# Expert stage: rectified rows turned by VectorE block transposes, low parts on GpSimd

### Which function is being tuned?

```python
def _moe2_ref(x, w_gate, w_output_gate, w1, w2):      # x: 3072 x 384, w1: 8 x 384 x 1024, w2: 8 x 1024 x 384
    logits = x @ w_gate
    e_idx = np.argmax(logits, axis=1)
    ...
    for e in range(E):
        mask = e_idx == e
        ...
        h = np.maximum(x[mask] @ w1[e], 0.0)
        ye = h @ w2[e]
        out[mask] = gate_w[mask, None] * eom[mask, e, None] * ye

def reference(**kwargs):
    ...
    attn_out = _attn_ref(**attn_kwargs)               # a linear recurrence over 768 steps
    ...
    x = _moe_ref(x=x, **moe_kwargs)                   # (h * cos(h)) @ w_out with h = x @ w_in
    return _moe2_ref(x=x, **moe2_kwargs)
```

### What was edited?

TensorE's eight transposes of `hrow` per slot go. In their place VectorE does sixteen block transposes, each of 32 partitions x 256 elements (eight blocks of 32 x 32), from `hrow` into a new SBUF tile `hT`, held once. ScalarE makes the high parts from `hT` in place of PSUM. The low parts, two subtractions of 128 x 512 per slot, move from VectorE to GpSimd, ahead of the gather and the scatter of the same slot in its queue. VectorE scales the rows of slot s-1 at the start of slot s, ahead of its other work, where before it scaled the rows of slot s at the end.

```diff
--- before.py
+++ after.py
@@ -233,6 +233,7 @@
     hT_hi = place("hT_hi", [P, FC2, P], F32R)
     hT_lo = place("hT_lo", [P, FC2, P], F32R)
     hrow = place("hrow", [P, F2])
+    hT = place("hT", [P, FC2, 4, BLOCK])
     ys = place("ys", [P, M])
     idx_in = place("idx_in", [P, 2], U32)
     idx_out = place("idx_out", [P, 2], U32)
@@ -364,7 +365,7 @@
     sT_copied = sem("sT_copied")
     hid = sem("hid")
     relu = sem("relu")
-    hT_ps = sem("hT_ps")
+    hT_moved = sem("hT_moved")
     hT_copied = sem("hT_copied")
     ffn_done = sem("ffn_done")
     y_out = sem("y_out")
@@ -729,7 +730,17 @@
                 in_offset=bass.IndirectOffsetOnAxis(ap=idx_in[:, par:par + 1], axis=0),
                 bounds_check=NTOK - 1, oob_is_err=False).then_inc(gathered[par], 16)
 
+        def low_hidden(s, hf):
+            wait_apart(pool, pool_passed, (hT_high, 2 * s + hf + 1), (ffn_done, s))
+            some = slice(hf * 4, hf * 4 + 4)
+            nc.gpsimd.tensor_tensor(hT_lo[:, some, :].rearrange("p f t -> p (f t)"),
+                                    hT[:, some, :, :].rearrange("p f q t -> p (f q t)"),
+                                    hT_hi.bitcast(F32)[:, some, :].rearrange("p f t -> p (f t)"),
+                                    ALU.subtract).then_inc(hT_copied, 1)
+
         def slot(s, par, before):
+            low_hidden(s, 0)
+            low_hidden(s, 1)
             if not past(s, 3):
                 gather(s + 3, 1 - par)
             wait_apart(pool, pool_passed, (idx_out_ready, s + 1), (y_out, s + 1))
@@ -1083,14 +1094,14 @@
             nc.scalar.copy(sT_hi[:, :, :].rearrange("p k t -> p (k t)"), bank[0][:, 0:M]).then_inc(sT_high, 1)
 
         def high_hidden(s, hf):
-            act.wait_ge(hT_ps, 2 * s + hf + 1)
+            act.wait_ge(hT_moved, s + 1)
             wait(act, ffn_done, s)
             nc.scalar.copy(hT_hi[:, hf * 4:hf * 4 + 4, :].rearrange("p f t -> p (f t)"),
-                           bank[5 + hf][:, :]).then_inc(hT_high, 1)
+                           hT[:, hf * 4:hf * 4 + 4, :, :].rearrange("p f q t -> p (f q t)")).then_inc(hT_high, 1)
 
         def rectify(s, hf):
             act.wait_ge(hid, 2 * s + hf + 1)
-            wait(act, hT_ps, 2 * s)
+            wait(act, hT_moved, s)
 
             nc.scalar.activation(hrow[:, hf * 512:hf * 512 + 512].rearrange("p (f q) -> p f q", f=4),
                                  bank[1 + hf][:, :].rearrange("p (q f) -> p f q", f=4), ACT.Relu).then_inc(relu, 1)
@@ -1599,17 +1610,29 @@
                                     sT_hi.bitcast(F32)[:, :, :].rearrange("p k t -> p (k t)"),
                                     ALU.subtract).then_inc(sT_copied, 1)
 
+        def move_blocks(s):
+
+            dve.wait_ge(relu, 2 * s + 2)
+            wait(dve, hT_high, 2 * s)
+            wait(dve, hT_copied, 2 * s)
+            for q in range(4):
+                for b in range(4):
+                    last = nc.vector.transpose(
+                        hT[b * BLOCK:(b + 1) * BLOCK, :, q, :],
+                        hrow[q * BLOCK:(q + 1) * BLOCK, :].rearrange("p (f b t) -> p f b t", f=FC2, b=4)[:, :, b, :])
+            last.then_inc(hT_moved, 1)
+
         def slot(s, par, before):
+            if not (isinstance(s, int) and s == 0):
+                scale_rows(s - 1, 1 - par)
             if not past(s, 3):
                 indices(s + 3, 1 - par, before + 1 + par)
-            for hf in range(2):
-                dve.wait_ge(hT_high, 2 * s + hf + 1)
-                nc.vector.tensor_tensor(hT_lo[:, hf * 4:hf * 4 + 4, :].rearrange("p f t -> p (f t)"),
-                                        bank[5 + hf][:, :],
-                                        hT_hi.bitcast(F32)[:, hf * 4:hf * 4 + 4, :].rearrange("p f t -> p (f t)"),
-                                        ALU.subtract).then_inc(hT_copied, 1)
             if not past(s, 2):
                 low_rows(s + 2)
+            if not past(s, 1):
+                move_blocks(s + 1)
+
+        def scale_rows(s, par):
             wait(dve, scattered, 16 * s)
             nc.vector.tensor_copy(idx_out[:, par:par + 1], slot_dst[:, bass.ds(s, 1)]).then_inc(idx_out_ready, 1)
             dve.wait_ge(ffn_done, s + 1)
@@ -1620,7 +1643,9 @@
         low_rows(0)
         low_rows(1)
         indices(2, 0, 1)
+        move_blocks(0)
         slots(dve, slot)
+        scale_rows(NS - 1, (NS - 1) % 2)
 
 
     @block.tensor
@@ -1864,22 +1889,12 @@
                               start=(kk == 0 and m == 0), stop=(kk == KC - 1 and m == 2))
             last.then_inc(hid, 1)
 
-        def turn_hidden(s, hf):
-            pe.wait_ge(relu, 2 * s + hf + 1)
-            wait(pe, hT_copied, 2 * s - 1 + hf)
-            for f in range(4):
-                last = nc.tensor.transpose(bank[5 + hf][:, f * P:(f + 1) * P],
-                                           hrow[:, hf * 512 + f * P:hf * 512 + (f + 1) * P], ident[:, :])
-            last.then_inc(hT_ps, 1)
-
         def slot(s, par, before):
             if not past(s, 1):
                 at_e = place_of(s + 1)
                 expert_landed(s + 1)
                 pe.wait_ge(sT_copied, s + 2)
                 hidden(s + 1, at_e, 0)
-            turn_hidden(s, 0)
-            turn_hidden(s, 1)
             if not past(s, 1):
                 hidden(s + 1, at_e, 1)
             if not past(s, 2):
```

### What did one profiled run look like?

The page is one execution under the profiler, slowest core; times in us unless marked ns, Lnnn a source line. Parts: engine busy times, 40 slices in busy tenths (PEclk is TensorE's granted clock), DMA queues, the critical chain, the costliest instruction groups (busy, mean ns, idle before and its releaser), DMA issues.

```text
span 1028.6 us, 22629 instructions
## 1 busy us (share of the span) xinstructions
PE 932.2 (91%) x7465; PEld 862.5 (84%) x7466; DVE 563.3 (55%) x970; ACT 571.7 (56%) x1042; POOL 261.5 (25%) x274
## 2 busy tenths in 40 slices
PE   3669888898899999999999999945899999999995
PEld 1457677787799999999999999945799999999995
DVE  5788888979775656565656565564222232222221
ACT  7878878876866666666666666630222222222221
POOL 1000000000153636262626263610122122122111
PEclk9889999999999999999999999975999999999998
DMA  9756879445375747474747464757787857861010
GB/s 172 110 84 101 140 127 154 74 95 165 118 243 188 235 165 241 153 240 150 242 150 241 150 225 168 244 182 242 245 258 248 260 186 245 265 212 35 30 40 2
DMA packets 214623, 175.49 MB, mean 171 GB/s; under 512 B 155175, under 2 KB 162402, under 8 KB 214176
## 3 DMA queue, kind: packets, MB, share of 16 engines
q1 hardware_dynamic: 207472, 163.23, 57.4%
q0 software_dynamic: 3968, 10.82, 3.2%
q10 hardware_dynamic: 3120, 0.59, 0.4%
HBM read 114.79 MB, written 61.18 MB: 171 GB/s over the span
## 4 chain that ended last, share of the span: by engine, by line
PE 75%; DVE 6%; DMA 6%; issue 5%; ACT 5%; SPq 2%; ACTq 0%; DVEq 0%; POOL 0%; POOLq 0%
PE bank L1783 21%; PE bank L1772 19%; PE bank L1893 13%; PE bank L1863 12%; DMA wexp<-expert_parts 3%; PE bank L1871 3%; PE bank L1712 2%; SPq L507 1%; PE bank L1839 1%; PE bank L1652 1%; PE bank L1659 1%; PE bank L1669 1%; PE bank L1692 1%; DMA gdec<-chunk_decays 1%; DVE aT L1345 1%
## 5 line engine op out<-in xcount | busy, mean ns | idle before, releaser
L1088 ACT CAST hT_hi<-bank 128x512 fp32r<-128x512 f32 x62 | 33.3, 589 | 184.3 <-PE bank L1871 184.3
L1783 PE MATMUL bank<-wout_hi,g_lo 128*128 128x400 f32 x384 | 132.2, 344 | 2.4 <-DVE g_lo L1566 2.4
L1783 PE MATMUL bank<-wout_lo,g_hi 128*128 128x400 f32 x384 | 132.6, 345 | 0.0
L1783 PE MATMUL bank<-wout_hi,g_hi 128*128 128x400 f32 x384 | 132.5, 345 | 0.0
L707 POOL TENSOR_TENSOR ew_lo<-ew_raw,ew_hi 128x512 fp32r<-128x512 f32 x96 | 128.6, 1339 | 14.5 <-issue 6.7
L1772 PE MATMUL bank<-x_hi,win_lo 128*128 (+1 forms) x384 | 128.9, 336 | 0.0
L1772 PE MATMUL bank<-x_hi,win_hi 128*128 (+1 forms) x384 | 128.7, 335 | 0.0
L1772 PE MATMUL bank<-x_lo,win_hi 128*128 (+1 forms) x384 | 128.6, 335 | 0.0
L1893 PE MATMUL bank<-wexp,hT_hi 128*128 x496 | 126.6, 336 | 0.0
L705 POOL CAST ew_hi<-ew_raw 128x512 fp32r<-128x512 f32 x96 | 65.5, 682 | 239.2 <-DMA ew_raw<-in_moe_w 239.1
L1024 ACT ACTIVATE kr<-bank 128x384 f32<-128x384 f32 x128 | 62.9, 491 | 103.1 <-PE bank L1772 103.0
(11 more groups left out here) (213 smaller groups left out, 1894.3 us busy)
## 6 DMA issues: line engine op xcount, KB each, us to landing
wexp<-expert_parts SPq DMA_DIRECT2D x96, 512.0 KB, 4.7
ew_raw<-in_moe_w SPq DMA_DIRECT2D x96, 256.0 KB, 2.9
expert_parts<-ew_hi SPq DMA_DIRECT2D x96, 256.0 KB, 2.0
expert_parts<-ew_lo SPq DMA_DIRECT2D x96, 256.0 KB, 2.4
ar<-in_a_re SPq DMA_DIRECT2D x24, 192.0 KB, 4.5
qs<-in_q SPq DMA_DIRECT2D x24, 192.0 KB, 3.3
ks<-in_k SPq DMA_DIRECT2D x24, 192.0 KB, 4.3
vs<-in_v SPq DMA_DIRECT2D x24, 192.0 KB, 3.4
```

The costliest lines, as they stand in the source:

```text
L1783: last = mm(bank[4 + t][:, 0:MG], a[:, f % 2, t * P:(t + 1) * P], w[f // FQ][:, f % FQ, :], start=(f == 0 and m == 0), stop=(f == FC - 1 a ...
```

### What were the times without the change?

| | |
|---|---|
| time, median of 3 runs | 1029.02 us (1028.55 to 1031.14) |
| the profiled execution's own time | 1030.36 us |
| its span in the profile | 1028.6 us |
| TensorE matmul busy, whole span | 932.2 us (91%) |
| in the expert stage, 724 to 1000 us, 276 us: | |
| TensorE matmul busy, granted clock | 273.38 us, 1.00 |
| VectorE busy | 75.74 us |
| ScalarE busy | 73.79 us |
| GpSimd busy | 58.29 us |
| longest waits of 700 to 1020 us on the other engines | ScalarE's hT_hi copies for the transposes: 184.3 us in 31 waits |

### Did it help?

Run time went up by 9.4%.

The changed kernel takes 1127.3 us (median of 4 runs, 1125.9 to 1128.0), the kernel before, timed with it, 1030.1 us. The ratio is 1.094 (95% interval 1.093 to 1.096): 97 us slower.

A forecast was written before the change was run, and what follows sets the result against it. The prediction took a closed ring through VectorE and GpSimd, 11.9 us a slot, as the bound: 2.4 us over about 29 slots (69 us) plus about 2 us of filling on 1029 us gave 1100 us, 8 in 10 between 1072 and 1126.

The forecast's parts named there:

- The gain on TensorE: Expert stage: eight transposes, 0.79 us a slot, leave TensorE; if nothing else bound, 31 slots give back 24 us, 1005 us.
- The ring: Expert stage, slot to slot: transposes, scaling, scatter issue and GpSimd's low parts wait on each other in a circle, 11.9 us.
- the price of a small transpose: VectorE's transposes of 256 elements per partition: 0.38 us each (0.34 to 0.43), scaled from 967 ns for 768; sixteen take 6.1 us.
- the low end of the forecast: Lower bound of the estimate for one VectorE transpose of 256 elements per partition: 0.34 us.
- The step after a scatter: GpSimd's queue: going from the issued scatter to its next instruction takes 0.3 us.
- The growth of a slot: Expert stage in steady state: each slot grows from 9.54 to 11.9 us, 2.4 us over about 29 slots, 69 us.
- The filling of the longer pipeline: Expert stage, outside the steady slots: filling the longer pipeline adds about 2 us.
- TensorE idle before the second product: Each slot: TensorE needs 8.75 us and idles some 3 us before the second matmuls, waiting for the low parts.
- ScalarE off the ring: Each slot: ScalarE's high parts run beside the scatter, so they add nothing to the 11.9 us.

### Why the forecast had the mechanism right and the size too small

**The main cause.** The change put its sixteen VectorE transposes, 7.2 us, on a closed ring of single buffers and queues: transposes of a slot, scaling of the slot before, GpSimd's issue of that scatter, GpSimd's low parts, and only then the transposes of the next slot. The ring takes 12.5 us; TensorE needs under 9. This is shown from three sides. With four transposes of 128 partitions in place of sixteen of 32 (1.4 us in place of 7.2) the kernel took 1010.1 us, where the changed kernel takes 1127.3 and the one before 1030.1; that kernel leaves out the moves between groups of 32 partitions, so it serves for its time alone. With the scatter moved behind the low parts in GpSimd's queue, and no other change, it took 1071.1 us. With the low parts back on VectorE it took 1057.2 us.

Taken one after the other, the scatter's place is worth 56 us (1127.3 to 1071.1), the low parts taken back to VectorE 14 more (to 1057.2), and 27 us are left for the transposes on VectorE, net of what TensorE gains. These shares hang on the order: shortening the transposes alone took away all of the loss. Every kernel here that makes the whole output with VectorE's transposes was slower than the one before.

**The gain on TensorE: right.** The forecast said that TensorE's eight transposes, 0.79 us a slot, would give back 24 us if nothing else came to bind, about 1005 us. With four transposes of 128 partitions, where TensorE binds again, the middle slots took 8.77 us in place of 9.53, 0.76 us less, and the kernel took 1010.1 us. Of the 5 us between, 3.6 are in the last slot (10.1 us where it was 6.5) and 0.5 in the first.

**The ring: right in its links, short in its sum.** The forecast named the ring told above, put it at 11.9 us a slot and added it up as below; it measured 12.48 us.

| link | forecast, us | measured, us |
|---|---|---|
| sixteen transposes | 6.1 | 7.2 |
| index copy and scaling | 0.8 | 0.7 |
| to GpSimd's start | 0.9 | 0.9 |
| scatter's issue and step to the next instruction | 1.3 | 1.0 |
| low parts | 2.7 | 2.5 |
| back to VectorE | 0.1 | 0.1 |

**The step that failed: the price of a small transpose.** It was scaled down from the one form in the trace of the kernel before (967 ns for 128 partitions x 768 elements) to 0.38 us, at most 0.43 us, for 256 elements. It measured 436 ns each and 0.45 us from one to the next ((7.18 - 0.436) / 15): the start's share was set too low, and no overlap came. Four transposes of 128 x 256 took 402 ns each and 0.34 us from one to the next ((1.41 - 0.402) / 3), so the low end of the forecast, 0.34 us, held for another form than the one used. The step after a scatter was put at 0.3 us, from a gather that follows one; ahead of a subtraction it is 0.02 us. This and the cheaper low parts happened to take back some 0.5 of the 1.1 us that sixteen transposes cost more than forecast. The Trainium skill, "VectorE: DVE Perf Modes", section "The TRN2 errata — SBUF-src ops pay a fixed extra latency per instruction", gives (N + 151) / 0.96 ns for an fp32 tensor_tensor; taken over to a transpose this is an estimate of 424 ns at N = 256, and the trace shows 436 ns.

**The sum: two terms too small.** The forecast was 1100 us, 1072 to 1126, and 1127.3 us was measured. The growth of a slot, put at 2.4 us over 29 slots (69 us), measured 2.95 us (9.53 to 12.48), 85.5 us. The filling of the longer pipeline, put at 2 us without a reason given, measured 6.4 us in the first slot and another 4.9 us in the last (11.34 us where it was 6.48), 11.3 us together. The first slot's second product started 2.3 us later, took 2.3 us longer at a granted clock of 0.61, and its scaling, behind the second slot's transposes, came 1.7 us later still; the last slot's second product took 7.3 us in place of 4.3 at a clock of 0.57. With either term right and the other as forecast the sum would have been about 1116 or 1109 us, so it took both.

**TensorE idle before the second product: right.** Some 3 us a slot were forecast, spent waiting for GpSimd's low parts; it waited 82 us in 31 waits, 2.6 us each. The forecast left out that its granted clock then falls (0.91 over 780 to 1080 us, where it was 1.00). In the steady slots of this kernel that costs nothing: with sixteen more transposes a slot on TensorE, whose result nobody reads, the clock was 0.97 and the time 1126.9 us.

**ScalarE off the ring: right for this kernel.** It is on the ring that lies just below, where VectorE waits for ScalarE's rounding of the input rows. With a second place for the turned rows (`hT`), which frees VectorE from waiting for GpSimd, the kernel still took 1107.7 us, and VectorE waited 81 us in 28 waits for that rounding. With TensorE kept busy besides it took 1075.9 us.

### What carries over to other kernels?

When work leaves the busiest engine for idle ones, add up the closed ring of single buffers and queue positions that it enters, not the busy time of the engines: here the busiest engine, TensorE, was busy for 10.35 us of a slot of 12.48. In an in-order queue, put what the critical path waits for ahead of what nobody waits for; one scatter moved back was worth 56 of the 97 us lost. Count the first and the last slot by themselves: they held 11.3 of the 97 us. Price many small instructions by a row of that very shape: a block transpose of 32 partitions x 256 took 436 ns, one of 128 x 256 402 ns.

### What did the runs show of the hardware?

- A VectorE transpose of 32 x 256 fp32 takes 436 ns (422 to 444 over all 496, of which four in sixteen stay in their own 32 partitions and the rest write to another group), of 128 x 256 402 ns; back to back they start 0.45 and 0.34 us apart. Why the narrow ones, each written to other partitions than the last, do not overlap was not tried. The Trainium skill, "VectorE: DVE Perf Modes", section "The three transpose paths", says that a VectorE transpose gives a 4 x 4 grid of independently transposed 32 x 32 blocks and not one 128 x 128 transpose. The time of the wide form, no longer for four times the blocks, fits this. The changed kernel moves blocks from each of four groups of 32 partitions to each of four, one instruction for each pair, which makes sixteen.
- With a second place for `hT`, nearly 4 us in which TensorE was busy 0.27 us were followed by more than 5 us at a granted clock of 0.50, and then 0.99 under steady work. Keeping TensorE busy was worth 32 us there, where it lay on the ring (1107.7 against 1075.9 us), and nothing in the changed kernel, where it did not (1127.3 against 1126.9 us). The Trainium skill, "TensorE: Matmul & The Clock Gate", section "Part 1: The HAM clock gate (the "warmup" mystery)", says that the clock falls to 1.2 GHz when the engine has been idle and returns to 2.4 GHz under sustained work; the rows agree.
- GpSimd's subtraction of 128 x 512 takes 1.28 us, VectorE's 0.69 us. From the end of VectorE's scaling to the start of GpSimd's scatter 0.90 us pass in the kernel before and 0.91 us after.
